# One round of attention points spread over steps 13 to 28 of the first tile, and the first x loaded in four pieces

### What does this kernel compute?

```
# attention with a state (delta rule), B=4, H=8, S=768, D=48
k_n = k / (norm(k) + 1e-6)
for t in range(S):
    y[t]  = q[t] @ state
    state = state + beta[t] * outer(k_n[t], v[t] - state @ k_n[t])
x = y, as 3072 tokens x 384
# first mixture layer, w_in 384x2048, w_out 2048x384
x = square(relu(x @ w_in)) @ w_out
# second layer, w1, w2, w3 384x768, w_out2 768x384
out = maximum(maximum(x @ w1, x @ w2), x @ w3) @ w_out2
```

### What was edited?

Two things change. The points of round 1 are merged into steps 13 to 28 of tile 0 in place of 17 to 29. Counted from 0, the 14 points on TensorE then stand one behind each of the steps 14 to 27: X1, K4, T1, K5, Q2, R2, V2, Y2, S2, Q3, R3, V3, Y3, S3. Before, they stood behind steps 17 to 28, with R2 and V2 both behind step 22, and Y3 and S3 both behind step 28.

The first x (tile 0) is loaded by group g as well as by chunk: each of x_hi and x_lo comes in four pieces of 128 columns in place of two of 256, and each piece waits only for the stores of its own group. The stores are counted on semaphores of their own for each group.

```diff
@@ -132,7 +132,8 @@
         v_p, v_set = sem("v_p"), sem("v_set")
         s_p, s_set = sem("s_p"), sem("s_set")
         y_p, yh_set, yl_set, st_y = sem("y_p"), sem("yh_set"), sem("yl_set"), sem("st_y")
-        st_y0 = [sem("st_first_y_hi"), sem("st_first_y_lo")]
+        st_y0_hi = [sem("st_first_y_hi_g0"), sem("st_first_y_hi_g1")]
+        st_y0_lo = [sem("st_first_y_lo_g0"), sem("st_first_y_lo_g1")]
         ld_x0, ld_x = sem("ld_x0"), [sem(f"ld_x_{k}") for k in range(KM)]
         h_p, relu_set, g_set, gh_set, gl_set = sem("h_p"), sem("relu_set"), sem("g_set"), sem("gh_set"), sem("gl_set")
         acc_p, xo_set, st_x2 = sem("acc_p"), sem("xo_set"), sem("st_x2")
@@ -195,7 +196,7 @@
         for t in range(NR):
             steps = feed(t)
             if t + 1 < NR:
-                begin, end = (17, 29) if t == 0 else (2, 27)
+                begin, end = (13, 28) if t == 0 else (2, 27)
                 steps = merged(steps, chain(t + 1), begin, end) + [("x", t + 1)]
             if t + 1 == NR:
                 for n in range(NW2):
@@ -338,12 +339,13 @@
                             rows = slice(CK * e, CK * e + D)
                             sp.dma_start(dst[(e + g) % 2][:, :, at + P * g:at + P * g + P],
                                          src[rows, g].bitcast(F32).rearrange("d (n b) t -> d n (b t)", b=NB)
-                                         ).then_inc(st_y if s > 1 else st_y0[0], 16)
+                                         ).then_inc(st_y if s > 1 else st_y0_hi[g], 16)
 
             def x_first(j):
-                sp.wait_ge(st_y0[0], N_ST // 2 * (j + 1))
-                cols = slice(NG * P * j, NG * P * j + NG * P)
-                sp.dma_start(x_hi[:, :, cols].bitcast(F32), xh_v[:, :, cols]).then_inc(ld_x0, 16)
+                for g in range(NG):
+                    sp.wait_ge(st_y0_hi[g], N_ST // 4 * (j + 1))
+                    cols = slice(P * (NG * j + g), P * (NG * j + g + 1))
+                    sp.dma_start(x_hi[:, :, cols].bitcast(F32), xh_v[:, :, cols]).then_inc(ld_x0, 16)
 
             def x_load(t):
                 sp.wait_ge(st_y, N_ST * 2 * t)
@@ -405,7 +407,7 @@
                     if i < 2:
                         x_first(i)
                     if i == 1:
-                        sp.wait_ge(ld_x0, 64)
+                        sp.wait_ge(ld_x0, 128)
                         qb_load(2)
                         qb_load(3)
                 elif what == "x" and i:
@@ -518,7 +520,8 @@
             def y_stored(s):
 
                 if 1 <= s <= 2:
-                    ae.wait_ge(st_y0[0], N_ST // 2 * s)
+                    for g in range(NG):
+                        ae.wait_ge(st_y0_hi[g], N_ST // 4 * s)
                 elif s:
                     ae.wait_ge(st_y, N_ST * (s - 2))
 
@@ -530,11 +533,12 @@
                     for e in range(2):
                         nc.scalar.dma_start(yl_v[(e + g) % 2][:, :, at:at + P],
                                             y_lo[CK * e:CK * e + D, g].bitcast(F32).rearrange("d (n b) t -> d n (b t)", b=NB)
-                                            ).then_inc(st_y0[1], 16)
-                ae.wait_ge(st_y0[1], N_ST // 2 * (s + 1))
-                cols = slice(NG * P * s, NG * P * s + NG * P)
+                                            ).then_inc(st_y0_lo[g], 16)
                 xl_v = x1_lo.rearrange("(k p) c -> p k c", p=P)
-                nc.scalar.dma_start(x_lo[:, :, cols].bitcast(F32), xl_v[:, :, cols]).then_inc(ld_x0, 16)
+                for g in range(NG):
+                    ae.wait_ge(st_y0_lo[g], N_ST // 4 * (s + 1))
+                    cols = slice(P * (NG * s + g), P * (NG * s + g + 1))
+                    nc.scalar.dma_start(x_lo[:, :, cols].bitcast(F32), xl_v[:, :, cols]).then_inc(ld_x0, 16)
 
             def result_high(s):
                 y_stored(s)
@@ -807,7 +811,8 @@
 
             def result_low(s):
                 if 1 <= s <= 2:
-                    ve.wait_ge(st_y0[1], N_ST // 2 * s)
+                    for g in range(NG):
+                        ve.wait_ge(st_y0_lo[g], N_ST // 4 * s)
                 elif s:
                     ve.wait_ge(st_y, N_ST * (s - 2))
                 for g in range(NG):
@@ -1050,7 +1055,7 @@
             def hidden(i):
                 t, f = i // NF, i % NF
                 if i == 0:
-                    pe.wait_ge(ld_x0, 64)
+                    pe.wait_ge(ld_x0, 128)
                     pe.wait_ge(w_lo_set, W_PARTS * KM)
                     pe.wait_ge(s_set, 4)
                 if i >= 2:
```

### What does the profiler show before the change?

The page is one execution under the profiler, slowest core; times in us unless marked ns, Lnnn a source line. Parts: engine busy times, 40 slices in busy tenths (PEclk is TensorE's granted clock), DMA queues, the critical chain, the costliest instruction groups (busy, mean ns, idle before and its releaser), DMA issues.

```text
span 932.2 us, 22384 instructions
## 1 busy us (share of the span) xinstructions
PE 859.4 (92%) x9952; PEld 719.9 (77%) x9952; DVE 454.0 (49%) x646; ACT 319.6 (34%) x523; POOL 184.7 (20%) x143
## 2 busy tenths in 40 slices
PE   4083998989999999999999999999999999999997
PEld 3083887768788888887878887888888888888886
DVE  5967956794885388449841101213223233323222
ACT  3320443334434433543454336642121211212111
POOL 1085331221323131323232223420000000000000
PEclk7557998999999999999999999999999999999999
DMA  9526201441324133303331228003020202010001
GB/s 272 156 63 179 52 16 56 128 147 36 104 71 135 36 104 81 125 19 103 88 119 36 53 84 291 1 0 102 1 69 1 69 1 68 1 34 1 17 18 34
DMA packets 47504, 69.21 MB, mean 74 GB/s; under 512 B 4912, under 2 KB 30896, under 8 KB 47024
## 3 DMA queue, kind: packets, MB, share of 16 engines
q1 hardware_dynamic: 44944, 66.21, 24.3%
q10 hardware_dynamic: 2464, 1.57, 0.6%
HBM read 48.89 MB, written 18.87 MB: 73 GB/s over the span
## 4 chain that ended last, share of the span: by engine, by line
PE 87%; DVE 5%; DMA 3%; issue 2%; SPq 1%; POOL 1%; ACT 1%; ACTq 0%; POOLq 0%; DVEq 0%
PE att L891 31%; PE hid L891 29%; PE acc L891 27%; DMA x_lo<-x_lo_scratch 1%; POOL act_lo L460 1%; DMA ka<-in_k_t 1%; DVE gb L672 1%; DMA x_lo_scratch<-y_lo 1%; DVE rw L715 1%; DVE tb L719 1%; DVE rw L744 1%; DMA qb<-in_k_t 1%; SPq L339 1%; DVE rw L733 0%; DVE tb L748 0%
## 5 line engine op out<-in xcount | busy, mean ns | idle before, releaser
L460 POOL TENSOR_TENSOR act_lo<-act,act_hi 128x512 fp32r<-128x512 f32 x96 | 133.9, 1396 | 394.3 <-ACT act_hi L481 394.3
L481 ACT ACTIVATE act_hi<-act 128x512 fp32r<-128x512 f32 x132 | 83.3, 631 | 249.5 <-DVE act L876 143.7
L891 PE MATMUL hid<-x_hi,w_in_hi 128*128 128x512 f32 x288 | 117.3, 407 | 13.1 <-DMA x_lo<-x_lo_scratch 13.0
L891 PE MATMUL acc<-act_hi,w_out_hi 128*128 128x512 f32 x288 | 117.8, 409 | 1.9 <-POOL act_lo L460 1.2
L891 PE MATMUL hid<-x_lo,w_in_hi 128*128 128x512 f32 x288 | 113.6, 394 | 0.0
L891 PE MATMUL acc<-act_lo,w_out_hi 128*128 128x512 f32 x288 | 113.3, 393 | 0.0
L891 PE MATMUL hid<-x_hi,w_in_lo 128*128 128x512 f32 x288 | 113.3, 393 | 0.0
L891 PE MATMUL acc<-act_hi,w_out_lo 128*128 128x512 f32 x288 | 113.1, 393 | 0.0
L876 DVE TENSOR_TENSOR act<-att,act 128x512 f32<-128x512 f32 x54 | 37.4, 692 | 137.1 <-PE att L891 137.1
L560 ACT ACTIVATE act<-hid 128x512 f32<-128x512 f32 x96 | 57.3, 597 | 134.0 <-PE hid L891 131.2
L891 PEld LDWEIGHTS hid<-x_hi,w_in_hi 128*128 128x128 f32 x288 | 54.6, 190 | 27.4 <-DMA x_lo<-x_lo_scratch 11.0
(11 more groups left out here) (125 smaller groups left out, 1451.7 us busy)
## 6 DMA issues: line engine op xcount, KB each, us to landing
kb<-in_k_t SPq DMA_DIRECT2D x24, 192.0 KB, 3.5
qb<-in_q_t SPq DMA_DIRECT2D x24, 192.0 KB, 3.6
bv<-in_v_tok SPq DMA_DIRECT2D x12, 384.0 KB, 3.2
kn<-in_k_tok SPq DMA_DIRECT2D x12, 384.0 KB, 3.6
x_hi_scratch<-y_hi SPq DMA_DIRECT2D x48, 96.0 KB, 2.5
x_scratch<-x_out SPq DMA_DIRECT2D x6, 768.0 KB, 4.1
out<-x_out SPq DMA_DIRECT2D x48, 96.0 KB, 2.2
ka<-in_k_t SPq DMA_DIRECT2D x22, 192.0 KB, 3.3
```

The costliest lines, as they stand in the source:

```text
L460: nc.gpsimd.tensor_tensor(act_lo[:, i % 2, :], act[:, i % 2, :], act_hi[:, i % 2, :].bitcast(F32), ALU.subtract).then_inc(gl_set, 1)
L481: return nc.scalar.activation(dst, src, ACT.Copy, scale=scale)
L891: return nc.tensor.matmul(dst, lhsT, rhs, start=start, stop=stop)
```

### How fast was the old version?

| | before |
|---|---|
| time, median of 3 | 936.97 us |
| the profiled execution, its own time | 934.0 us |
| its span | 932.2 us |
| mean granted clock of TensorE | 0.957 of full |
| TensorE busy | 859.4 us (92%) |
| VectorE, ScalarE, GpSimd busy | 454.0, 319.6, 184.7 us |
| TensorE share of the chain that ended last | 87% |
| TensorE idle ahead of hid matmuls, put down to the load of x_lo | 13.0 us in 2 places |

### What happened to the run time?

The edit saved 0.98% of the run time.

| | before | after |
|---|---|---|
| time, median of 20 runs each | 936.35 us | 926.84 us (923.08 to 929.94) |
| ratio, 95% interval | | 0.9902 (0.9887 to 0.9916) |
| the profiled execution, its own time | 934.0 us | 927.05 us |
| its span | 932.2 us | 925.3 us |
| mean granted clock of TensorE | 0.957 | 0.955 |

By the ratio the kernel is 9.2 us faster (7.9 to 10.6 us). The two profiled spans differ by 6.9 us only; single executions of one kernel differ by some us, in part in round 0, where the granted clock changes from one execution to the next (0.60 to 0.65 until 93 us in seven of the eight traces of this document, 0.88 in the eighth). For one stretch the table gives the trace: from the first H of tile 0 (93.17 us before, 93.09 us after) to X2, the first point of round 2 (206.47 us and 200.18 us). From X2 to the end of the span the two kernels take 725.7 and 725.1 us.

The account below looks back on a forecast made before the run. TensorE, busy 92% of the span, was taken to set the end where the change acts. The terms 1.3 + 1.9 + 1.6 + 1.7 + 0.5 = 7.0 us gave 930.0 us, range 926.5 to 934.5 us.

Parts of the forecast that it names:

- the wait of V2: Round 1 in tile 0: V2 no longer right behind R2, so its wait of 1.27 us for bv goes; 1.3 us.
- the first x: Load ahead of tile 0: the last piece is half as large; estimated 0.5 us saved, most of 4.16 us not bytes.
- the distance of Y3: End of tile 0: Y3 two steps earlier, so of the 3.66 us wait about 2.0 us stay, 1.7 us go.
- the slow step: Nine matmuls at 157.63, behind V2's wait: 4.14 us where such a step takes 2.27 us; 1.9 us should go.
- breaking the pair of Y3 and S3: End of round 1: S3 no longer right behind Y3, which removes a wait of 1.61 us; counted as 1.6 us.
- The quicker clock behind a shorter wait for x: Start of tile 1: a quicker clock behind the shortened wait may add a little; no figure given.
- The fear that the pieces would queue up: First x: four pieces queue, the last lands 4.16 us later; with the chain waiting as before, about 941 us.
- The other fear: Round 1: points starting three steps earlier meet VectorE busy and wait as before; with the queued pieces, about 941 us.

### Why was the prediction right in the total, and where its steps missed?

The forecast was a gain of 7.0 us, to 930.0 us, in a range from 926.5 us. The kernel took 926.84 us, 0.9902 of the time before (0.9887 to 0.9916), a gain of 9.2 us. The direction and the main place were right. The total lies only 0.3 us inside the range, and the errors of the terms have both signs and in part cancel. Of the five terms the wait of V2 and the first x were right in kind, the distance of Y3 was too small, the slow step hardly went, and breaking the pair of Y3 and S3 was priced where it is worth nothing by itself.

**The main cause: two more steps of work behind the end of round 1.** The last y of a tile has to be split, stored and loaded back as x. From the end of Y3 to the first hidden matmul of tile 1 this turn took 13.7 us before (182.7 to 196.4 us) and 12.8 us after (176.7 to 189.5 us), and TensorE works beneath it on what is left of tile 0. Before, three steps and S3 were left: 8.4 us of work, with a wait of 1.61 us ahead of S3 and of 3.66 us for x. Afterwards five steps and S3 were left: TensorE was busy for 12.55 of the 12.80 us. Four kernels with the first x in pieces differ only in the placing and show the price. With pairs of points kept, Y3 behind step 26 in place of 28 moved the ratio from 0.9978 to 0.9926; with one point behind each step, from 0.9950 to 0.9902. That is 0.0052 and 0.0048, or 4.7 us on average, half of the whole gain of 9.2 us.

These runs move Y3 and S3 together, and a second chain of nearly the same length begins at S3: VectorE takes up the new state in the middle of the inversion for round 2 and works on to tx, for which X2 waits. Before, x was the later of the two: tx was written at 204.5 us, 1.9 us ahead of X2. In the changed kernel X2 waits for tx, and the chain that ended last runs over VectorE:

```profile
180.52 0.06 DVE st L809
...
197.96 2.08 DVE tx L760
```

So the two added steps cover both chains, and how much of the 4.7 us belongs to each is not shown.

**Term too small: the distance of Y3 from the end of the tile, forecast at 1.7 us.** The prediction found 11.7 us of work beneath an unchanged turn of 13.7 us and so left 2.0 us of waiting. The work was 12.55 us: the five steps took 2.2 us on average, not 2.1, and the matmuls of S3 take 1.64 us, as the row ahead of the prediction has it, not 1.2. And the turn itself was 0.9 us shorter: from the end of Y3 to the issue of the first load of x_lo it was 8.1 us (to 184.77 us) after and 9.0 us (to 191.70 us) before. The wait came out at 0.17 us at the start of tile 1 and 1.1 us within its first step.

**Term without a price of its own: the wait ahead of S3, forecast at 1.6 us for breaking the pair.** It lies beneath the same turn. The waits there are the turn less the work beneath it, so only the work that the two steps add shortens them; in the prediction's own figures 1.6 and 1.7 us are together just that, 8.4 us of work raised to 11.7. The sum of the two could stand, the split could not. Breaking the pair only moves the wait. With one point a step but Y3 left behind step 28 the waits for x came to 5.4 us, as much as both waits before (1.61 and 3.66 us). And with S3 put back right behind Y3 in the changed kernel its 1.61 us came back while the 1.26 us of waits for x vanished; the kernel took 926.29 us, ratio 0.9898 (0.9884 to 0.9913), the same as without the pair. S3 began 0.7 us earlier there, so VectorE's chain was not lengthened either. The two terms together were forecast at 3.3 us; the four kernels measured about 4.7 us.

**Step that held: V2 no longer behind R2, forecast at 1.3 us.** V2's wait of 1.27 us for bv is gone. Its matmuls, which ran from 155.66 for 1.96 us before, took 1.08 us after, but that is the lower clock, which now falls on another step (below). Without pairs the ratio is 0.0028 and 0.0024 lower at the same place of Y3, about 2.4 us. Each of the two differences is about as large as its uncertainty; and as the pair of Y3 and S3 shows no cost, the pair of R2 and V2 is what is left.

**Step that failed outright: the slow step, forecast at 1.9 us.** The prediction took the nine matmuls of 4.14 us for a consequence of the wait of V2. After, V2 waits for nothing and a step of 3.84 us is still there, now directly behind R2: 0.3 us less, not 1.9. In two kernels with the pair of R2 and V2 kept and the first x in pieces, the step behind V2 took 2.87 and 2.91 us and V2 1.96 us, so that the lower clock cost some 1.5 us there, as much as the 1.6 us in the changed kernel. Spreading the points moved the slow stretch and did not remove it; why it cost 2.8 us in the trace before is open. The slow stretch follows from the wait ahead of R2, which the change does not touch:

```profile
153.25 1.15 PE L891 MATMUL att<-st,kb 48*64 48x48 f32 x64 [1.55 <-issue]
```

The profile puts that wait down to issue, but VectorE names the cause: Q2's bank is emptied only when the gathers (gb) are through, in the timeline of the kernel after:

```profile
140.60 5.99 DVE L676 STREAM_TRANSPOSE gb<-am 128x1024 f32<-128x1024 f32 x3 [3.86 <-ACT am L483]
141.54 2.08 PE L896 MATMUL att<-qb,kb 48*64 48x64 f32 x64
146.62 1.29 DVE L792 TENSOR_TENSOR mt<-att,mask 128x512 f32<-128x512 f32 x2
...
147.41 1.15 PE L896 MATMUL att<-st,kb 48*64 48x48 f32 x64 [1.52 <-issue]
```

Q2 was done at 143.6 us, its mask product began at 146.62 us behind 5.99 us of gathers, and R2 (the matmuls at 147.41) needs half of it. Over the wait, R2 and the slow step the granted clock was 0.74 on average, in the stretches on both sides 1.00. Steps at the full 2.4 GHz take 2.04 or 2.27 us. The step of 4.14 us before ran, together with V2 ahead of it, at a granted clock of 0.51, close to 1.2 GHz throughout, so most of the 3.84 us ran at the lower level too. With R2 one step further back TensorE had no wait there, the clock stayed at 1.00 and the step took 2.27 us. The Trainium skill (TensorE: Matmul & The Clock Gate, HAM oscillation) describes a clock that falls while TensorE waits for DMAs, for some 3 to 5 us in its case, so that the next matmuls start slow. The trace agrees for the wait of 3.66 us ahead of tile 1 in the kernel before: the six matmuls behind it ran at a granted clock of 0.53. The wait ahead of R2, 1.52 us, is shorter than any of these. With R2 further back the kernel paid for the step with a later Y3: 2.9 us of waits for x in place of 1.3, and in total 928.06 us, ratio 0.9915 (0.9895 to 0.9936), not better than the changed kernel.

**The quicker clock behind a shorter wait for x, named without a figure, gave nothing.** The six slow matmuls before ended as the last piece of x for this step landed, at 199.41 us, so that their slowness lay beneath the load:

```profile
193.60 5.82 DMA x_lo<-x_lo_scratch
...
199.46 5.04 PE hid L891 x21
```

**The first x in pieces, forecast at 0.5 us.** With the pieces alone the kernel took 0.9978 (0.9962 to 0.9995) of the time before, 2.1 us less, with 0.5 to 3.6 us in the interval. With the points spread the pieces made less of a difference, 0.9911 without them and 0.9902 with them, 0.8 us, within the uncertainty. The wait ahead of tile 0 does not measure it: with whole loads it was 9.34 us in one trace and 7.96 us in another, with pieces 7.75 us in the changed kernel and 6.6 to 8.7 us in the others, as round 0 ends differently in each. From the split of the last y to the first H of tile 0 it took 10.9 and 10.4 us with whole loads and 9.0 to 10.0 us in the six traces with pieces, about 1.2 us less on average. The loads from issue to landing, whole (the kernel before) and in pieces (after), in the stretch from 60 to 96 us:

```profile
x_lo<-x_lo_scratch ACTq DMA_DIRECT2D x2, 384.0 KB, 3.8
```

```profile
x_lo<-x_lo_scratch ACTq DMA_DIRECT2D x4, 192.0 KB, 2.9
```

Half the bytes took 0.9 us less, and only the last half has to wait for the last stores. The fear that the pieces would queue up and the last one land a whole load later is refuted: the last piece landed 2.96 us after its issue. The Trainium skill (DMA: Bandwidth & Descriptors, Anatomy of one DMA) splits a DMA issued from GpSimd into a fixed cost of about 2.0 us and its bytes at 436 GB/s; an estimate by that rule gives 0.45 us for 192 KB less. These loads are issued from ScalarE. The measured 0.9 us is larger, and it decides.

**What binds next.** In the changed kernel X2, the first point of round 2, waits 0.54 us for tx, the last product of VectorE's inversion, so that a still shorter turn of x alone would gain nothing there. The other fear, that the earlier points of round 1 would meet VectorE unready, did not come true: none of them has a new wait, and the wait ahead of R2 was there before. X2 waits as long (0.53 us) with the points at their old places and the first x in pieces.

### What carries over to other kernels?

Where a tile's last result has to go through memory before the next tile can begin, measure the turn from its last matmul to the landed load, and put independent work of that length behind it; here two more steps of 2.27 us beneath a turn of 13 us were worth about 4.7 us. Waits that lie beneath one and the same turn have no price one by one: together they are the turn less the work beneath it, and taking one away without adding work only lengthens the other. Behind a slow stretch look for the first wait ahead of it, not for the nearest one, and look at what the other engine did in the meantime where the profile only says issue.

### What did the runs show of the hardware that was not expected?

Two things. Behind a wait of 1.52 us and a point of small matmuls TensorE's clock was down for most of the next step, at a cost of 1.6 us (3.84 against 2.27 us), and with the wait gone it was not. The length of the wait alone does not decide it: behind the wait of 1.61 us ahead of S3, in the kernel before and with S3 put back behind Y3, the granted clock stayed at 1.00. What makes the difference is not shown.

And two of VectorE's products of two SBUF tensors took 1 us longer where they began just behind a subtraction on GpSimd. The timeline of the kernel after:

```profile
98.35 0.51 DVE L719 TENSOR_TENSOR rw<-tb,gb 128x338 f32<-128x338 f32 x1
...
99.34 1.30 POOL L462 TENSOR_TENSOR act_lo<-act,act_hi 128x512 fp32r<-128x512 f32 x1 [16.13 <-ACT act_hi L483]
99.44 1.62 DVE L719 TENSOR_TENSOR rw<-tb,gb 128x392 f32<-128x392 f32 x1
```

The product of 392 elements began 0.10 us behind the subtraction on GpSimd and took 1.62 us; before, with GpSimd idle, the same product took 0.57 us. It ended 0.4 us after GpSimd did. The Trainium skill (SBUF — State Buffer, Who interferes with whom) has VectorE and GpSimd share a port pair that one of them holds for a whole instruction, also against a VectorE instruction with two inputs in SBUF; the trace agrees. Such meetings are part of why the end of the inversion shifts: tx of round 1 began at 118.78 us before and at 123.17 us after, 4.4 us later, with the first H of tile 0 at the same time (93.17 and 93.09 us). Of that, 1.65 us were there when the product of 392 elements began (97.79 and 99.44 us), and this product and the next one, of 450 elements, took 1.05 us longer each. X1, at 126.0 us, still found tx ready.
